# Row sums and row maxima of masked attention by other routes, with a new order of work per head, in a mixer kernel on one core

**Trace summary.** How to read it: one execution, slowest core, us unless ns; L and a number is a source line. 1 busy time by engine, 2 the same in 40 slices (tenths; PEclk the granted TensorE clock), 3 DMA queues, 4 the chain that set the end, 5 groups by cost and what they waited for, 6 DMA issues and landing times.

```text
span 745.9 us, 12217 instructions
## 1 busy us (share of the span) xinstructions
PE 736.0 (99%) x4200; PEld 626.7 (84%) x4200; DVE 382.9 (51%) x613; ACT 308.9 (41%) x579; POOL 307.3 (41%) x341
## 2 busy tenths in 40 slices
PE   8999999999999999999999999999999999999998
PEld 8877777777776999998998999989999887888886
DVE  7767676767676698512131132113123596248633
ACT  5688888888885434211111121111124452025301
POOL 4389999998999810780000000000023254004400
PEclk9999999999999999999999999999999999999999
DMA  5343234323420310900000000000031000010001
GB/s 111 84 110 87 68 88 97 83 67 88 98 60 15 130 57 4 335 1 1 0 0 0 0 0 0 0 0 1 1 128 56 15 1 0 29 56 0 0 14 70
DMA packets 55728, 36.50 MB, mean 49 GB/s; under 512 B 40081, under 2 KB 48273, under 8 KB 55185
## 3 DMA queue, kind: packets, MB, share of 16 engines
q1 hardware_dynamic: 55120, 32.66, 16.1%
q0 software_dynamic: 576, 3.43, 1.3%
HBM read 27.03 MB, written 3.15 MB: 40 GB/s over the span
## 4 chain that ended last, share of the span: by engine, by line
PE 95%; DVE 2%; ACT 1%; issue 1%; POOL 1%; DVEq 0%; POOLq 0%
PE PS L700 91%; PE PS L724 1%; PE PS L1084 1%; PE PS L1124 1%; PE PS L984 1%; PE PS L827 1%; PE PS L1052 1%; DVE mneg L1468 0%; ACT ops L1168 0%; ACT E L1184 0%; DVE fold L1611 0%; POOL vr L658 0%; DVE vr L1762 0%; DVE st L1809 0%; DVE vr L1804 0%
## 5 line engine op out<-in xcount | busy, mean ns | idle before, releaser
L1719 DVE SCALAR_TENSOR_TENSOR hL<-PS,hH 128x384 fp32r<-128x384 f32 x64 | 35.7, 558 | 201.5 <-ACT hH L1360 201.5
L700 PE MATMUL PS<-ops 98*128 98x384 f32 (+1 forms) x576 | 129.9, 355 | 2.5 <-DVE mneg L1468 1.4
L1360 ACT ACTIVATE hH<-PS 128x384 fp32r<-128x384 f32 x64 | 31.5, 492 | 224.7 <-PE PS L700 224.7
L700 PEld LDWEIGHTS PS<-ops 98*128 98x128 f32 (+1 forms) x576 | 95.7, 189 | 31.1 <-DVE mneg L1468 9.8
L1468 DVE TENSOR_REDUCE mneg<-PS 128x1 f32<-128x768 f32 x96 | 91.6, 957 | 38.4 <-PE PS L700 37.7
L546 POOL TENSOR_TENSOR esum<-esum,E 128x768 f32<-128x768 f32 x56 | 102.3, 1826 | 2.7
L1184 ACT ACTIVATE E<-PS 128x384 f32<-128x384 f32 x192 | 83.8, 488 | 46.4 <-PE PS L700 43.9
L700 PE MATMUL PS<-unTH,W1L 128*128 128x384 f32 x256 | 86.3, 337 | 0.0
L700 PE MATMUL PS<-unTH,W1H 128*128 128x384 f32 x256 | 86.2, 337 | 0.0
L700 PE MATMUL PS<-unTL,W1H 128*128 128x384 f32 x256 | 85.9, 336 | 0.0
L700 PE MATMUL PS<-W2H,hL 128*128 128x512 f32 x192 | 75.9, 395 | 0.0
(11 more groups left out here) (192 smaller groups left out, 1456.7 us busy)
## 6 DMA issues: line engine op xcount, KB each, us to landing
ops<-ops SPq DMA_DIRECT2D x30, 192.0 KB, 2.9
W1R<-in_moe_w_ch_dram SPq DMA_DIRECT2D x16, 256.0 KB, 2.9
W2R<-in_moe_w_ch_dram SPq DMA_DIRECT2D x4, 1024.0 KB, 6.8
qk<-in_k_dram SPq DMA_DIRECT2D x32, 96.0 KB, 2.6
qk<-in_q_dram SPq DMA_DIRECT2D x32, 96.0 KB, 2.8
vn<-in_v_dram SPq DMA_DIRECT2D x32, 96.0 KB, 2.6
out_dram<-X SPq DMA_DIRECT2D x12, 256.0 KB, 2.0
WsgR<-in_moe_w_sg_dram SPq DMA_DIRECT2D x1, 2304.0 KB, 8.2
```

The costliest lines, as they stand in the source:

```text
L700: return pe.matmul(dst, lhs, rhs, start=start, stop=stop, **kw)
L1360: act.activation(M1["hH"][:, f % 2, :], PS[:, f % 2, 0:HALF], ACT.Relu).then_inc(hhi_done, 1)
L1719: dve.scalar_tensor_tensor(M1["hL"][:, f % 2, :], PS[:, f % 2, 0:HALF], 0.0, rd(M1["hH"][:, f % 2, :]), ALU.max, ALU.subtract).then_inc(hl ...
```

**Old kernel.**

| what | value |
|---|---|
| time, median of 3 | 747.91 us |
| profiled execution, own time / span | 747.74 us / 745.9 us |
| TensorE busy over the span | 736.0 us (99%) |
| GpSimd busy, 100 to 140 us | 37.39 of 40 us |
| ScalarE busy, 100 to 140 us | 32.98 of 40 us |
| VectorE busy, 100 to 140 us | 28.98 of 40 us |
| TensorE clock granted, every stretch | 1.00 |
| row-sum products, 14 heads, 168 records | first at 50.8 us, last at 246.3 us |
| ScalarE copy of the maximum's rows, 2x768 | 0.80 us each |
| GpSimd sums of the values, per head | 0.75 + 0.32 + 0.32 us |
| chain that ended last, TensorE's share | 95% |

**Reference program.**

```python
q_bits = (np.einsum('bhsd,dk->bhsk', q, proj) > 0)
k_bits = (np.einsum('bhsd,dk->bhsk', k, proj) > 0)
...
mask = q_bucket[:, :, :, None] == k_bucket[:, :, None, :]
scores = scale * np.matmul(q, k.transpose(0, 1, 3, 2))
scores = np.where(mask, scores, -1000000000.0)
scores = scores - np.max(scores, axis=-1, keepdims=True)
attn = np.exp(scores)
attn = attn / (np.sum(attn, axis=-1, keepdims=True) + 1e-09)
return np.matmul(attn, v)
# then: x + real(fft2(x)), a ReLU MLP on its normalised rows, and a gated MLP that mixes tokens
```

**Patch.**

- `max_rows`: one product with 12 weight columns gives all six tiles' maxima, upper and lower, as 12 x 128. ScalarE copies these to `mrow`, and two DMA transfers (`place_rows`) write them into rows 96 and 97 of `qP`. The first head stays as it was. `scores` of a head now waits for the transfers (`rows_in`).
- `denominators`: two products with ones as 64 weight columns and the summed E as the moving operand, 384 columns each; ScalarE copies the result to `sumT`, two transfers (`place_sums`) spread one row of each half over the partitions as `den`, and `head_output` reads them there.
- The sum over V is one VectorE reduction instead of three GpSimd additions.
- The orders of all engines within a turn are new. On TensorE the first scores of head g move from the end of the turn before to the start of its own, and `turn_back` moves to the end. The ScalarE copy of the transposed halves is two calls at two places, and the GpSimd sums of E run in one turn. The sequence that fills the pipeline is rewritten in the same way; its clock-keeping products go from 64 to 54, beside the 7 ahead of it.

```diff
+            def place_rows(t, ahead):
+                s = t.slot(ahead)
+                sp.wait_ge(m_done, t.head(ahead) + 1)
+                for part in range(2):
+                    row = MROW + part
+                    sp.dma_start(rd(A["qP"][row:row + 1, s, :]).rearrange("o (j q) -> o j q", j=T),
+                                 rd(A["mrow"][part * T:(part + 1) * T, :])).then_inc(rows_in, 16)
...
+            def place_sums(t, ahead):
+                sp.wait_ge(sumT_done, t.head(ahead) + 1)
+                for a in range(2):
+                    sp.dma_start(A["den"][:, a * TH:(a + 1) * TH],
+                                 A["sumT"][a * D:a * D + 1, :].rearrange("o (p c) -> o p c", c=TH)).then_inc(den_in, 16)
...
-                pe.wait_ge(split_done, h + 1)
-                for j in range(T):
-                    last = mm(row_banks(t, ahead)[:, j // TH, tile(j % TH)], A["mz"][:, m, j, :], ident_r[:, :], True, True)
+                    for j in range(T):
+                        last = mm(row_banks()[:, j // TH, tile(j % TH)], A["mz"][:, m, :, j], ident_r[:, :], True, True)
+                else:
+                    last = mm(PS[0:2 * T, PREP_BANK, 0:P], A["mz"][:, m, :, :].rearrange("p h j -> p (h j)"), ident_r[:, :], True, True)
                 last.then_inc(m_rdy, 1)
...
-                if kt == 0:
+                if kt == 0 and is_first(t, ahead):
                     pe.wait_ge(m_done, g + 1)
+                elif kt == 0:
+                    pe.wait_ge(rows_in, 32 * g)
...
             def denominators(t, ahead):
                 g = t.head(ahead)
                 pe.wait_ge(esum_step, SUM_STEPS * g + SUM_STEPS)
-                for j in range(T):
-                    last = mm(PS[:, SUM_BANK, DEN_AT + 2 * j:DEN_AT + 2 * j + 2], e_sum(t, ahead)[:, tile(j)], ones[:, 0:2], True, True)
+                pe.wait_ge(pv_out, g + OUT_FREE)
+                for a in range(2):
+                    last = mm(PS[a * D:(a + 1) * D, SUM_BANK, 0:HALF], ones[:, 0:D], e_sum(t, ahead)[:, half(a)], True, True)
+                last.then_inc(sum_rdy, 1)
+
+            def turn_back(t, ahead):
+                g = t.head(ahead)
+                pe.wait_ge(sumT_done, g + 1)
+                pe.wait_ge(raw_done, g + 1)
+                for c in range(TH):
+                    last = pe.transpose(PS[:, SUM_BANK, tile(c)], A["outT"][:, tile(c)], ident[:, :])
                 last.then_inc(ot_rdy, 1)
...
                 t = Time(it, u)
+                if t.has(0):
+                    scores(t, 0, 0)
                 if t.has(2):
                     hash_bits(t, 2, 1)
                 if t.has(1):
-                    scores_for_max(t, 1, 2)
+                    scores_for_max(t, 1, 3)
                 if t.has(0):
                     scores(t, 0, 1)
...
                     values(t, -1, 2)
                 if t.has(1):
-                    scores_for_max(t, 1, 3)
+                    scores_for_max(t, 1, 4)
...
-                if t.has(-1) and not late(t, -1):
-                    turn_back(t, -1)
-                if t.has(1):
-                    scores_for_max(t, 1, 4)
-                if t.has(0):
-                    values(t, 0, 0)
                 if t.has(1):
                     scores_for_max(t, 1, 5)
                 if t.has(0):
+                    values(t, 0, 0)
                     scores(t, 0, 3)
+                if t.has(2):
+                    scores_for_max(t, 2, 0)
                 if t.has(-1) and not late(t, -1):
                     denominators(t, -1)
-                if t.has(2):
-                    scores_for_max(t, 2, 0)
                 if t.has(0):
                     scores(t, 0, 4)
                 if t.has(3):
...
                 if t.has(1):
                     max_rows(t, 1)
-                if t.has(0):
-                    scores(t, 0, 5)
                 if t.has(2):
                     scores_for_max(t, 2, 1)
                 if t.has(0):
                     values(t, 0, 1)
-                if t.has(1):
-                    scores(t, 1, 0)
+                    scores(t, 0, 5)
+                if t.has(2):
+                    scores_for_max(t, 2, 2)
+                if t.has(-1) and not late(t, -1):
+                    turn_back(t, -1)
...
             def rows_of_maximum(t, ahead):
                 act.wait_ge(m_rdy, t.head(ahead) + 1)
-                copy(halves(A["qP"][MROW:KFULL, t.slot(ahead), :]), row_banks(t, ahead)).then_inc(m_done, 1)
+                if is_first(t, ahead):
+                    copy(halves(A["qP"][MROW:KFULL, t.slot(ahead), :]), row_banks()).then_inc(m_done, 1)
+                else:
+                    if t.looped or t.head(ahead) >= 2:
+                        act.wait_ge(rows_in, 32 * (t.head(ahead) - 1))
+                    copy(A["mrow"][0:2 * T, :], PS[0:2 * T, PREP_BANK, 0:P]).then_inc(m_done, 1)
...
+            def raw_sums(t, ahead):
+                g = t.head(ahead)
+                act.wait_ge(sum_rdy, g + 1)
+                if t.looped or g:
+                    act.wait_ge(den_in, 32 * g)
+                copy(A["sumT"][:, :].rearrange("m (p c) -> m c p", c=TH),
+                     PS[:, SUM_BANK, 0:HALF].rearrange("m (c p) -> m c p", c=TH)).then_inc(sumT_done, 1)
...
                 if t.has(3):
...
+                    upper_queries(t, 3)
                 if t.has(1):
                     split_upper(t, 1)
                 if t.has(0):
+                    exponentials(t, 3)
+                if t.has(-1) and not late(t, -1):
+                    raw_sums(t, -1)
+                if t.has(0):
+                    exponentials(t, 4)
+                if t.has(1):
+                    rows_of_maximum(t, 1)
...
                     w1_upper(t, 0)
-                    exponentials(t, 4)
...
-                if t.has(1):
-                    rows_of_maximum(t, 1)
                 if t.has(0):
                     exponentials(t, 5)
...
+            def sum_values(t, ahead):
+                s = t.slot(ahead)
+                dve.wait_ge(v_in[s], 32 * t.turn(ahead) + 32)
+                dve.tensor_reduce(A["vsum"][:, s, :], A["vn"][:, s, :, 0:D].rearrange("p j d -> p d j"), AX.X,
+                                  ALU.add).then_inc(vsum_step, 1)
...
                     dve.wait_ge(ot_rdy, g + 1 + TURN_FREE)
-                    bank, at = SUM_BANK, DEN_AT + 2 * T
-                    sums = PS[:, SUM_BANK, DEN_AT:DEN_AT + 2 * T:2]
+                    dve.wait_ge(den_in, 32 * g + 32)
+                    bank, at = SUM_BANK, DEN_AT
```

More of the change, by code:

```diff
@@ L113, in mixer_kernel @@
                    ("low_rows", [P, S], F32), ("bit_off", [P, 4], F32),
-                   ("esum0", [P, S], F32), ("outT", [P, HALF], F32))
+                   ("esum0", [P, S], F32), ("outT", [P, HALF], F32), ("sumT", [P, HALF], F32), ("den", [P, T], F32), ("mrow", [P, P], F32R))
         fft = run(after_t1,
@@ L281, in max_banks, with row_banks @@
             return PV_BANK if is_first(t, ahead) and j % 2 else SM_BANK
-        def row_banks(t, ahead):
-            bank = PV_BANK if is_first(t, ahead) else PREP_BANK
-            return PS[0:2, bank:bank + 2, 0:HALF]
+        def row_banks():
+            return PS[0:2, PV_BANK:PV_BANK + 2, 0:HALF]
         MEAN_AT, DEN_AT = 400, HALF
@@ L433, in first_times @@
                 move_halves(fill, 3)
+                place_rows(fill, 1)
             def one_time(it, u):
@@ L444, in one_time @@
                     move_halves(t, 3)
+                if t.has(-1) and not late(t, -1):
+                    place_sums(t, -1)
+                if t.has(1):
+                    place_rows(t, 1)
             times(sp, one_time, first_times)
@@ L518, in w1_lower @@
                                    ALU.subtract).then_inc(w1_lo, 1)
[L520 to L532, removed]
             def sum_exponentials(t, ahead, step):
@@ L540, in sum_exponentials @@
                     if t.looped or g >= 2:
-                        pool.wait_ge(ot_rdy, g - 1)
+                        pool.wait_ge(sum_rdy, g - 1)
                     first = A["E"][:, e_slot(t, ahead, 0), :]
@@ L551, in split_lower @@
                 pool.wait_ge(split_hi, g + 1)
-                pool.tensor_tensor(A["mz"][:, m, :, 1], A["mneg"][:, s, :], rd(A["mz"][:, m, :, 0]),
+                pool.tensor_tensor(A["mz"][:, m, 1, :], A["mneg"][:, s, :], rd(A["mz"][:, m, 0, :]),
                                    ALU.subtract).then_inc(split_done, 1)
@@ L561, in first_times @@
             def first_times():
-                sum_values(fill, 0, 0)
-                sum_values(fill, 0, 1)
                 split_lower(fill, 0)
[L565 to L568, removed]
+                sum_exponentials(fill, 0, 0)
                 split_lower(fill, 1)
[L570 to L576, removed]
-                matches(fill, 0)
[L578 to L584, removed]
+                matches(fill, 0)
+                sum_exponentials(fill, 0, 1)
+                matches(fill, 1)
```

(155 more changed lines are left out.)

10 lines of the change are left out of this document (5 added, 5 removed).

**Effect.** Slower: a run takes 1.8% more time than it did.

The changed kernel took 762.68 us (median of four runs, 755.21 to 763.75) against 747.88 us before. The medians differ by 14.8 us: it became slower. The ratio of the means is 1.0176 (interval 1.0112 to 1.0241).

The account below looks back on a forecast made before the run. The prediction took TensorE to bound the kernel: 747.9 us, less 11.9 us of TensorE work, plus 4 us (about 3 us of stalls, 1 us in the drain), gave 740 us, range 735 to 745.5 us.

Parts of the forecast that it names:

- the drain, which has less filler work, to lose another 1 us: In the last heads' turns, TensorE was expected to lose another 1 us, on top of its stalls per head.
- TensorE bounds the turn: In the steady state TensorE was taken as the bound, busy 40.00 of 40 us, with GpSimd next at 37.39.
- what leaves its list comes off the time: Work removed from TensorE should shorten each head: 0.53 us from row sums, 0.30 us from the maximum, 11.9 us in all.
- The forecast's own turn of 15.04 us: Time per head before the change, read from the row-sum products of 14 heads: 195.5 / 13 = 15.04 us.
- The maximum's single product: On TensorE, one product at 0.06 us replaces six at 0.36 us, saving 0.30 us a head, 4.5 us over 15.
- The four row-sum records: On TensorE, four records at about 0.72 us replace twelve at 1.25 us, saving 0.53 us a head, 7.4 us over 14.
- The wait for the rows in the steady state: Before a head's first scores, 3.3 us of work against a 0.6 us copy and 2.9 us transfer: stall 0 to 0.4 us.
- Other engines would not take over: GpSimd gives up 1.4 us per head, ScalarE swaps and gains short copies, VectorE has room; none should become the bound.
- The strongest way to the other side: Small transfers take about 4 us, TensorE stalls 1 us or more on 15 heads: 752 us; chance of slower 0.08.

**Why the prediction was wrong.**

**The main cause.** The change makes TensorE wait, once per head, for a small DMA transfer that carries the row maxima. It also starts the load of 3.4 MB of tables for the next stage earlier in GpSimd's order, at 239.3 instead of 253.1 us. For the last head the small transfer met these loads; it took 7.2 us, TensorE stood idle for 5.3 us, its clock fell from 2.4 to 1.2 GHz, and about 35 us of work ran at that level. Shown by runs: with the table loads held back until the rows had landed the kernel took 742.1 us instead of 762.7; with the loads left early and the gap filled with dummy products it took 747.5 us. Hence 15.1 us of the loss are the clock and 5.5 us the wait, and without both the change gains 5.7 us against 747.8 us. A wait of 5.5 us put into the kernel before, at the same point, made it 770.0 us.

**The step that failed** was "the drain, which has less filler work, to lose another 1 us"; the drain is the last heads' turns, in which the pipeline empties. The step took the landing time of a transfer from its median over the whole kernel (2.9 us) and applied it to the drain, where the table loads run. The trace of the kernel before showed them: they were issued at 253.1 us, and the DMA engines were 96% busy from 255 to 260 us, at 378 GB/s. The full diff showed the rest: the call `load_tables` moves ahead of `finish_head` and of the sums of E in the turn in which the last head's rows are made, and the forecast does not speak of it. The step also priced a stall at its own length. In place of 1 us stand 5.5 + 15.1 = 20.6 us.

**TensorE bounds the turn: right; what leaves its list comes off the time: only in part.** It stayed busy for 39.9 to 40.0 us in 40, and a turn went from 14.95 to 14.52 us, 0.43 us less where 0.75 us had left the list. Of the difference 0.2 us is the wait for the rows; the other 0.1 us a turn lies in small waits that were not taken apart. With the rows copied by ScalarE 0.45 us left the list, and the turn shrank by 0.16 us; over 60 to 220 us TensorE's weight loads waited 13.7 us for ScalarE's exponentials and 9.3 us for VectorE's maxima, against 6.0 and 6.6 us before the change. (The forecast's own turn of 15.04 us was read up to the last record of the last group; from group to group it is 14.95. The sum did not use it.)

**The terms of the gain.** The maximum's single product was priced at 0.06 us and took 0.06. The four row-sum records were priced at 0.72 us and took 0.80. Together 0.75 us a head were saved, not 0.83.

**The wait for the rows in the steady state**, forecast as 0 to 0.4 us a head and about 3 us in all, was right: the scores at the start of a head come 0.45 us after the transposes in the median, and 0.25 us where the rows are copied by ScalarE instead. That is 0.2 us a head, 3 us over 15 heads. How it came about was luck in part. The forecast put 2.9 us, the median of a larger transfer, between ScalarE's copy and the landing. In one turn these were 0.3 us until SyncE began, 0.8 us for the first of two issues, and 1.8 us from the second issue to the landing, which happen to add up to the same.

**The sum without the collision.** With the table loads held back the kernel took 742.1 us, 2.1 us more than the forecast's 740: 1.1 us of it is the price of the row sums (0.08 us on 14 heads), the rest, about 1 us, is of the size of the small waits above.

**Other engines would not take over: right for the steady state.** GpSimd went from 37.39 to 34.74 us busy in 40, ScalarE from 32.98 to 34.18, VectorE from 28.98 to 32.04. In the drain it was wrong: the transfer of the row sums of head 13 took 9.0 us and held VectorE for 10.3 us. In the changed kernel TensorE's own stall hid this; with the rows copied and the tables still early it surfaced, and the kernel took 756.7 us, 746.7 with the tables later.

**The strongest way to the other side** was named as slow transfers on all 15 heads with a stall of 1 us each, which gave 752 us. The transfer was the right suspect, but it was one head, through large transfers beside it, and three quarters of the loss came from the clock.

**What to carry to other kernels.**

Before a copy is replaced by a small DMA transfer that an engine waits for, look at every stage in which the wait will stand, and list the bulk loads issued near it, in the new order and not in the old one: transfers of 1.5 and 3 KB that land in about 2 us elsewhere took 7 to 9 us beside 3.4 MB of loads. Issue the bulk load after the last small transfer has landed; here that one wait cost nothing and was worth 20.6 us. A TensorE gap of some 5 us cost three to four times its length here, because the work behind it ran at half clock; where such a gap can't be removed, dummy products in it can keep the clock, as they did here.

**What the runs showed of the hardware.**

The clock did not come back with the work. In the changed kernel TensorE was busy for 9.8 us of 10 from 250 to 260 us and for 19.42 us of 20 from 260 to 280 us, and the granted clock was 0.50 in both stretches; it rose at about 285 us, during the Fourier products. In the kernel before with a wait of 5.5 us put in, it was busy for 26.00 us of 26 from 260 to 286 us, at 0.50 throughout, and the clock rose at about 291 us, again some 5 us into the Fourier products. A shorter wait was enough too, and the return could be quicker: with the rows copied by ScalarE, TensorE waited 2.7 us among the Fourier products, the clock was 0.50 when it resumed at 280.75 us, and 1.00 again from 287 us. The Trainium skill, in "TensorE: Matmul & The Clock Gate", Part 1, says that idleness drops the engine to half rate and that sustained work releases it. These traces agree with the first half, and show that busy rows alone do not tell when the second happens. What decides the release stays open: no run varied it alone.

The times spread with the clock. The four runs of the changed kernel had mean clocks of 0.974 to 0.986, and the one with 0.986 took 755.21 us; with the table loads held back and no fall of the clock five runs lay within 0.14 us. The kernel before is not free of such a fall: 6 of its 38 further runs had a mean clock of 0.993 and took 752.4 to 752.6 us instead of 747.8. None of these was profiled, so where it falls there is not known.

Small transfers were held up by large ones on another queue. The Trainium skill, in "DMA: Bandwidth & Descriptors", Queues, rings and completion order, says that each DMA engine takes turns between its queue rows packet by packet. By that rule one would expect a transfer of 1.5 or 3 KB to be delayed little; the measured landings of 7.2 and 9.0 us, against a median of 2.1 us for the row sums, are about those of the table loads beside them (5.6 to 9.5 us), and the measurement decides. They landed at 250.2 and 250.5 us, when the last of the loads did (250.7 us). Which part of the path was full was not tried.
